# One more reciprocal per half kept in SBUF, and the next half's second first-layer group moved ahead of a product

### What does this kernel compute?

```python
w = softmax(weight_gen, axis=-1)                       # (2, 4096, 8 heads, 7 taps)
x = sum over k of w[..., k] * x_pad[:, s + k, head]    # causal window of 7 tokens
h = x @ moe_w_in;  x = (h - tanh(h)) @ moe_w_out
h = x @ moe2_w_in
P = a[0] + a[1]*h + a[2]*h**2 + a[3]*h**3
Q = 1 + abs(b[0])*abs(h) + abs(b[1])*h**2
out = (P / (Q + 1e-6)) @ moe2_w_out
```

### Which lines change?

The reciprocal of a half's third last chunk goes to its slot of `lin` instead of PSUM bank 3. The second first-layer group, which uses this bank, therefore waits for the chunk two before it (`done - 4`), and ScalarE's exponential of the third last chunk for none. On TensorE the three left products stand behind the second, third and fourth group of the short phase instead of the first, third and fourth.

```diff
             if cc < 2:
-                return g2_ready, blk * NC + done - 3 + cc
+                return g2_ready, blk * NC + done - (3 if cc == 0 else 4)
             return num_ready, blk * NC + done - 3 + cc

         def reciprocal_of(c):

-            return hid[:, 2 + c % 2, :] if c % HALF < HALF - 2 else lin[:, c % A_SLOTS, :]
+            return hid[:, 2 + c % 2, :] if c % HALF < HALF - 3 else lin[:, c % A_SLOTS, :]
...
-                            elif 1 <= cc < HALF - 1:
+                            elif 1 <= cc < HALF - 2:
                                 act.wait_ge(g2_ready, j - 2)
...
-                        if has2(left) and not last(n) and cc in (0, 2, 3):
-                            down2_chunk(left, left_c - LAG2 + (0, 2, 3).index(cc))
+                        if has2(left) and not last(n) and 1 <= cc <= LAG2:
+                            down2_chunk(left, left_c - LAG2 + cc - 1)
```

### Where does the old version spend its time?

One profiled execution on the slowest core, in us unless ns is written; L12 is line 12 of the kernel. 1 busy time (PEld: TensorE's weight loads), 2 busy tenths in 40 slices (PEclk: granted clock), 3 DMA queues, 4 the chain that ended last, 5 costly groups with the idle time before them and its releaser, 6 DMA issues.

```text
span 1341.3 us, 20481 instructions
## 1 busy us (share of the span) xinstructions
PE 1270.7 (95%) x6016; PEld 1070.5 (80%) x6016; DVE 1161.1 (87%) x1765; ACT 1204.7 (90%) x1938; POOL 984.1 (73%) x717
## 2 busy tenths in 40 slices
PE   0989999999999999999999999999999999999986
PEld 0668888888888888888888888888888888888765
DVE  6968988889898888988888898888989888898798
ACT  2469999999999999999999999999999999999987
POOL 6597797777878777788777879777787877744533
PEclk9989999999999999999999999999999999999989
DMA  8301000000100100010000000000010000000000
GB/s 202 115 1 33 1 19 28 12 33 0 44 0 12 33 12 33 0 44 0 12 33 12 33 0 21 24 12 33 4 41 0 12 33 12 1 1 13 1 12 13
DMA packets 12256, 31.57 MB, mean 24 GB/s; under 512 B 1220, under 2 KB 7490, under 8 KB 11712
## 3 DMA queue, kind: packets, MB, share of 16 engines
q1 hardware_dynamic: 11936, 31.19, 7.5%
q10 hardware_dynamic: 288, 0.00, 0.0%
HBM read 24.89 MB, written 6.29 MB: 23 GB/s over the span
## 4 chain that ended last, share of the span: by engine, by line
DVE 32%; issue 28%; POOL 23%; ACT 8%; PE 6%; DMA 1%; POOLq 1%; DVEq 0%; SPq 0%; ACTq 0%
POOL g_lo L269 8%; DVE work L554 7%; DVE hid L561 6%; DVE work L567 5%; DVE work L647 4%; POOL mix_sum L175 4%; POOL prod L187 4%; POOL work L284 4%; DVE work L643 3%; DVE g L603 2%; POOL mixed L171 2%; DVE work L561 2%; ACT L347 2%; DMA work<-in_moe_w_in 1%; PE acc L431 1%
## 5 line engine op out<-in xcount | busy, mean ns | idle before, releaser
L269 POOL TENSOR_TENSOR g_lo<-g,g_hi 128x512 fp32r<-128x512 f32 x256 | 331.2, 1316 | 194.7 <-ACT g_hi L314 194.0
L284 POOL TENSOR_TENSOR work<-work 128x512 f32<-128x512 f32 x256 | 332.2, 1298 | 140.5 <-ACT work L366 137.2
L431 PE MATMUL acc<-down,work 128*128 128x192 f32 x2048 | 381.7, 330 | 24.2 <-DVE work L567 19.9
L431 PEld LDWEIGHTS acc<-down,work 128*128 128x128 f32 x2048 | 342.8, 190 | 65.5 <-DVE work L567 45.6
L404 PE MATMUL hid<-in_hi,up_hi 128*128 128x512 f32 x512 | 239.2, 467 | 14.8 <-DVE in_tail L505 5.2
L603 DVE TENSOR_TENSOR g<-hid,g 128x512 f32<-128x512 f32 x256 | 173.3, 687 | 66.7 <-ACT g L340 65.7
L643 DVE TENSOR_TENSOR work<-work,hid 128x512 f32<-128x512 f32 x256 | 174.7, 682 | 60.5 <-ACT work L362 60.4
L366 ACT ACTIVATE work<-work,slope 128x512 f32<-128x512 f32 x256 | 208.1, 813 | 0.0
L405 PE MATMUL hid<-in_lo,up_hi 128*128 128x512 f32 x512 | 204.5, 400 | 0.0
L406 PE MATMUL hid<-in_hi,up_lo 128*128 128x512 f32 x512 | 204.2, 399 | 0.0
L407 PE MATMUL hid<-in_tail,up_tail_hi 128*128 128x512 f32 x512 | 203.0, 396 | 0.0
(11 more groups left out here) (74 smaller groups left out, 2061.2 us busy)
## 6 DMA issues: line engine op xcount, KB each, us to landing
x_rows<-in_x SPq DMA_DIRECT2D x14, 960.0 KB
out<-res SPq DMA_DIRECT2D x16, 384.0 KB, 2.3
work<-in_moe_w_in SPq DMA_DIRECT2D x2, 1024.0 KB, 10.4
work<-in_moe_w_in SPq DMA_DIRECT2D x4, 512.0 KB, 13.4
taps<-in_weight_gen SPq DMA_DIRECT2D x16, 112.0 KB, 2.0
work<-in_moe_w_out SPq DMA_DIRECT2D x1, 1536.0 KB, 21.7
down<-in_moe_w_out SPq DMA_DIRECT2D x1, 1536.0 KB, 9.8
x_rows<-in_x SPq DMA_DIRECT2D x1, 768.0 KB
```

Of the source, the lines that this page charges most:

```text
L269: nc.gpsimd.tensor_tensor(g1_lo[:, cc, :], g1[:, cc % G_SLOTS, :], g1_hi[:, cc, :].bitcast(F32), ALU.subtract).then_inc(lo1_ready, 1)
L284: nc.gpsimd.tensor_tensor(quad[:, jj % W_SLOTS, :], quad[:, jj % W_SLOTS, :], lin[:, jj % A_SLOTS, :], ALU.mult).then_inc(q_ready, 1)
L431: mm = nc.tensor.matmul(acc2[:, t // 2, t % 2 * D:(t % 2 + 1) * D], acts[:, t * P:(t + 1) * P], down2[:, c, :], start=(c == 0 and t % 2 == ...
```

### How fast was the old version?

| what | value |
|---|---|
| median of three runs | 1342.96 us |
| profiled execution, its time | 1343.09 us |
| profiled execution, its span | 1341.3 us |
| TensorE matmul (PE) busy | 1270.7 us, 95% |
| ScalarE (ACT) busy | 1204.7 us, 90% |
| VectorE (DVE) busy | 1161.1 us, 87% |
| GpSimd (POOL) busy | 984.1 us, 73% |
| mean granted TensorE clock | 0.994 |

### What was expected?

It took TensorE to bound the loop. Sixteen second halves at 0.3 us gave about 4.8 us, less 0.9 us for SBUF exponentials, about 4 us gained: 1338.8 us, between 1332.5 and 1343.2.

### Did it help?

The edit cost 4.2% of the run time.

The kernel became slower: 1400.11 us median of four runs (1397.51 to 1401.37) against 1343.01 us, a ratio of 1.0422 with a 95% interval of 1.0407 to 1.0438, or 57 us. The profiled execution took 1397.51 us with a span of 1395.7 us. The mean granted TensorE clock of the four runs is 0.992 to 0.995, before 0.994 in the profiled run. The two runs at 0.992 took about 3 us more than the two at 0.995, so the clock can explain a few of the 57 us at most.

A forecast was written before the change was run, and what follows sets the result against it.

The forecast's parts named there:

- TensorE bounds the loop, and its idle time ends with VectorE's last quotient step: Whole loop: TensorE busy 95% of the span; its idle time ends mostly with that step (L567), 19.9 us in 43 waits.
- The third last chunk's data is ready when TensorE has done two groups: Start of a second half: the product of chunk 5 starts near 677.8, data ready, behind the second first-layer group.
- The dearer SBUF operands cost 0.9 us: ScalarE's exponential to SBUF, one more a half: 631 instead of 602 ns, 32 times 29 ns, 0.9 us if all counted.
- About 4 us of gain from the second group ahead of the product: TensorE's short phase: 0.3 us gained in each of sixteen second halves, about 4.8 us, none in first halves, less 0.9 us.
- The strongest way to slower, 1344.5 us: ScalarE and VectorE set the pace, the wait only moves on, dearer SBUF operands stay; slower by over 0.2% had chance 0.09.
- The rivals: Of the follow-up experiments, against holding by GpSimd: TensorE's new order; the SBUF slot itself or ScalarE's neighbouring writes; no chances given.

### Why was the prediction wrong?

The main cause of the 57 us is that two VectorE steps are held by GpSimd in 27 of the 32 halves. With the reciprocal of the third last chunk in SBUF, the first two of the three quotient steps (lines 554 and 561) read and write SBUF alone, and in that place GpSimd is running a mixing step and a multiply. The 32 chunks' steps rose on average from 0.68 and 0.75 us to 1.63 and 1.61 us: 195.8 us for all such steps after, less 92.1 us for the 64 that there were before and less 32 x 1.43 us for the 32 in PSUM, is 57.9 us more on VectorE. With these two GpSimd instructions cut to 16 or 24 columns and their other work left out, in the otherwise unchanged new kernel, the steps took 0.69 and 0.75 us on average and the kernel 1338.1 us.

Point by point:

- *TensorE bounds the loop, and its idle time ends with VectorE's last quotient step.* Right, and the reason why the holding costs so much: the held steps lie directly on the path to the products for which TensorE waits. The waits at the products for the last quotient step grew from 19.9 to 67.8 us, 47.9 of the 57 us.
- *The third last chunk's data is ready when TensorE has done two groups.* This step failed. It took VectorE's end time from the trace before, and the change moves that time. In the profile after, at the start of a second half, TensorE has the two groups done, and then waits 1.64 us for this product and 0.73 us for the next.
- *The dearer SBUF operands cost 0.9 us.* This is the term that was mis-sized. ScalarE's part was right (631 ns to SBUF, 602 ns to PSUM, as before), but VectorE's was thought smaller still. It rested on the groups before, where all-SBUF steps took 692 and 746 ns, much as those with PSUM (682 and 749 ns). That mean was of steps that ran, all but one, while GpSimd was idle. The timeline before shows it, a step of the third last chunk, the first two steps of each of the last two chunks, GpSimd (POOL), and the product of TensorE behind the first group; other rows are left out:

```profile
635.35 1.54 POOL L187 TENSOR_TENSOR prod<-x_rows,taps 128x768 f32<-128x768 f32 x1
635.85 0.68 DVE L554 SCALAR_TENSOR_TENSOR work<-work,hid 128x512 f32<-128x512 f32 x1
...
638.05 1.57 PE L431 MATMUL acc<-down,work 128*128 128x192 f32 x8 [0.43 <-DVE work L567]
...
639.29 0.69 DVE L554 SCALAR_TENSOR_TENSOR work<-work 128x512 f32<-128x512 f32 x1
639.89 0.75 DVE L561 SCALAR_TENSOR_TENSOR work<-work,neg 128x512 f32<-128x512 f32 x1
...
641.36 0.68 DVE L554 SCALAR_TENSOR_TENSOR work<-work 128x512 f32<-128x512 f32 x1
641.97 0.74 DVE L561 SCALAR_TENSOR_TENSOR work<-work,neg 128x512 f32<-128x512 f32 x1
...
644.20 2.53 POOL L269 TENSOR_TENSOR g_lo<-g,g_hi 128x512 fp32r<-128x512 f32 x2 [5.68 <-ACT g_hi L314]
```

  All four `work` steps lie in the 5.68 us in which GpSimd had nothing to do. The step at 635.85, with the reciprocal in PSUM, ran beside a GpSimd instruction at full speed, and none of the 192 steps of its kind took more than 0.69 us. The order of the kernel before thus kept all-SBUF steps and GpSimd apart, and the change broke that for one chunk in eight. The trace before even had the holding once in these 64 steps of line 554, in one of the last blocks (the longest of them is 1111 ns, the median 685):

```profile
1307.49 0.68 DVE L567 SCALAR_TENSOR_TENSOR work<-work 128x512 f32<-128x512 f32 x1
1307.52 1.79 POOL L284 TENSOR_TENSOR work<-work 128x512 f32<-128x512 f32 x1 [1.85 <-ACT work L366]
...
1308.09 0.74 DVE L647 SCALAR_TENSOR_TENSOR work<-work,neg,hid 128x512 f32<-128x512 f32 x1
...
1308.75 1.11 DVE L554 SCALAR_TENSOR_TENSOR work<-work 128x512 f32<-128x512 f32 x1
```

  The step at 1308.75 started while GpSimd's multiply ran and ended 0.55 us behind it (1309.86 and 1309.31); the step at 1308.09, with an operand in PSUM, ran beside the same multiply at full speed.
- *About 4 us of gain from the second group ahead of the product: 0.3 us in each of sixteen second halves, none in first halves, less 0.9 us.* That the group fills part of the wait was right. With the two GpSimd instructions cut short in both kernels, the old took 1341.8 us and the new 1338.1 us, 3.7 us less, uncertain by about 2 us. That the total came out near 4 us is partly luck, for two errors balance. A second half gained about 0.09 us, not 0.3: TensorE's wait moved to the next product, as was said, but shrank only from 0.36 to 0.24 us in a sample. And a first half gained about 0.14 us, not nothing (sixteen of each make 3.7 us): TensorE waited for the quotient there too, 0.43 us at 638.05 in the timeline before, shown above. The gain needs both parts of the change: the new order alone took 1343.67 us, exactly as before, because the second group then waits for the bank instead.
- *The strongest way to slower, 1344.5 us.* It named the SBUF operands, but priced them by a mean of steps beside an idle GpSimd, and missed by 56 us.

The rivals are out. The new order on TensorE is not the cause: alone it changed nothing, and the SBUF slot with the old order took 1433 us in one execution, more still. Nor are the SBUF slots of the reciprocals slow as such, or slowed by ScalarE's writes beside them, since steps on them kept full speed with the two GpSimd instructions cut short and ScalarE's writes as they were. And the converse holds: in the kernel before, moving one GpSimd step a half into its idle time raised the step that it met from 692 to 1031 ns, 21.7 us in all, and the kernel from 1343.7 to 1361.9 us.

The Trainium skill has this in "SBUF — State Buffer", section "SBUF: two separate sides": VectorE and GpSimd share a port pair under an exclusive lock, held for a whole instruction, and a VectorE operation with two SBUF inputs competes for it against a GpSimd operation that reads SBUF. The traces agree, with the ends of the held steps 0.55 us behind GpSimd's and the full speed of steps with one input in PSUM. Had the diff been read with that rule, the question would have been what GpSimd does in those microseconds.

### What carries over to other kernels?

Before an operand of a VectorE instruction moves from PSUM to SBUF, look at the timeline for what GpSimd runs at that very time: here it made steps of 0.7 us last 1.8 us. Look also at the longest step of a group and not at its mean alone: one of 1.11 us among 64 of 0.69 us was the sign here. A mean duration holds only for the neighbours that it was measured beside, so a step that moves to another place in the schedule must be priced there. And an order of instructions that looks accidental, such as all-SBUF work standing in another engine's idle time, may be what keeps them fast.

### What did the runs show of the hardware that was not expected?

The holding works both ways. In the changed kernel GpSimd's multiply that started at 703.25, while VectorE's step ran, took 1.66 us, and the mean of this line rose from 1298 to 1329 ns. In the kernel before, the multiply that started at 1307.52, 0.03 us behind an all-SBUF step of VectorE, took 1.79 us, and that step its usual 0.68 us. In these samples the instruction that started first kept its time, and the other was held.

With the third last chunk's reciprocal in SBUF but the old order of products, in one execution of 1433.03 us, TensorE stood idle for 2.81 us at one place, and from the next group on ran matmuls 0.43 us apart instead of 0.23 us; in the 4 us from 638 the granted clock averaged 0.58, so mostly the lower of its two levels, 1.2 instead of 2.4 GHz. Of the 27 such waits in the loop, of 2.3 to 2.8 us, 17 were followed by matmuls 0.43 us apart and ten were not, among both the longer and the shorter ones, so the length of the wait alone does not decide it. Over that execution the clock averaged 0.972. The changed kernel, whose longest such wait is 2.1 us, kept 0.992 to 0.995. Of the 35.5 us between the spans of the two profiled executions (1431.2 and 1395.7 us), 22.1 us are longer busy time of TensorE's matmuls (1300.0 against 1277.9 us) and 13.4 us longer idle time. That the lower clock made the longer busy time is likely, but was not tested.
